# Moving the streamed buffers of an attention and MoE kernel to multiples of 64 bytes, with a pitch of 2048

### What is the reference?

```python
def mab(q, kv):                       # scale = 1/sqrt(C)
    s = scale * (q @ kv.transpose(0, 2, 1))
    s = s - s.max(-1, keepdims=True)
    a = np.exp(s)
    a /= a.sum(-1, keepdims=True) + 1e-09
    return a @ kv
# x: 1 x 12480 x 128, inducing: 32 x 128, fp32
h = mab(I, x)
x = mab(x, h).reshape(12480, 128)
# layer 1: w_in 128 x 2048, w_out 2048 x 128
g = x @ w_in;  x = np.maximum(0.01 * g, g) @ w_out
# layer 2: the same shapes, own weights
g = x @ w_in2; out = (g * (1.0 / (1.0 + np.exp(-1.702 * g)))) @ w_out2
```

### What does the change do?

The buffers that wide matmuls stream get slots of BANK = 512 elements (2048 bytes) in place of TOK = 500 (2000 bytes). Their declarations move ahead of the small buffers, and the two fillers go. The instructions read and write the same 500 columns as before. Ahead of a_stack the allocation is the same on both sides.

```diff
-        a_stack = sb("a_stack", [128, 2, TOK], fp32r)
+        a_stack = sb("a_stack", [128, 2, BANK], fp32r)
+        early = ExitStack()
+        x_tok = sb("x_tok", [BLOCK, 2, QUARTERS, 4, C], fp32, early)
+        probs = sb("probs", [BLOCK, 2, 4 * 128], fp32, early)
+        scores_t = sb("scores_t", [128, 2, WIDE], fp32, early)
+        early.close()
+        leaky = sb("leaky", [128, DEPTH, BANK], fp32)
+        relu_hi = sb("relu_hi", [128, DEPTH, BANK], fp32r)
+        relu_lo = sb("relu_lo", [128, DEPTH, BANK], fp32r)
...
+        gelu = sb("gelu", [128, DEPTH, BANK], fp32)
+        gelu_hi = sb("gelu_hi", [128, DEPTH, BANK], fp32r)
+        gelu_lo = sb("gelu_lo", [128, DEPTH, BANK], fp32r)
...
+        w_in1_sb = sb("w_in1_sb", [128, HIDDEN], fp32, early)
+        early.close()
+        y_hi = sb("y_hi", [128, 2, BANK], fp32r)
+        y_lo = sb("y_lo", [128, 2, BANK], fp32r)
+        out_sb = sb("out_sb", [128, 2, BANK], fp32)
         inducing_sb = sb("inducing_sb", [128, M], fp32)
         ident = sb("ident", [128, 128], fp32)
...
         mass2 = sb("mass2", [128, 3, WINDOW // SQUARE], fp32)
-        early = ExitStack()
-        x_tok = sb("x_tok", [BLOCK, 2, QUARTERS, 4, C], fp32, early)
...
-        leaky = sb("leaky", [128, DEPTH, TOK], fp32)
-        relu_hi = sb("relu_hi", [128, DEPTH, TOK], fp32r)
-        relu_lo = sb("relu_lo", [128, DEPTH, TOK], fp32r)
-        sb("rest_of_stage1", [128, (2 * QUARTERS * 4 * C + 2 * 4 * 128 + 2 * WIDE) - 3 * DEPTH * TOK], fp32)
...
-        gelu = sb("gelu", [128, DEPTH, TOK], fp32)
...
-        y_hi = sb("y_hi", [128, 2, TOK], fp32r)
-        y_lo = sb("y_lo", [128, 2, TOK], fp32r)
-        out_sb = sb("out_sb", [128, 2, TOK], fp32)
```

More of the change, by code:

```diff
@@ L87, in attention_moe_kernel @@
         lo_t = sb("lo_t", [128, WINDOW], fp32)
-        a_stack = sb("a_stack", [128, 2, TOK], fp32r)
+        a_stack = sb("a_stack", [128, 2, BANK], fp32r)
[7 more added lines that the diff above has]
+        relu_lo = sb("relu_lo", [128, DEPTH, BANK], fp32r)
+        assert 2 * QUARTERS * 4 * C + 2 * 4 * 128 + 2 * WIDE <= 3 * DEPTH * BANK
+        early = ExitStack()
+        w_out1_sb = sb("w_out1_sb", [128, HIDDEN], fp32, early)
+        w_in2_sb = sb("w_in2_sb", [128, HIDDEN], fp32, early)
+        w_out2_sb = sb("w_out2_sb", [128, HIDDEN], fp32, early)
+        early.close()
+        gelu = sb("gelu", [128, DEPTH, BANK], fp32)
+        gelu_hi = sb("gelu_hi", [128, DEPTH, BANK], fp32r)
+        gelu_lo = sb("gelu_lo", [128, DEPTH, BANK], fp32r)
+        assert 3 * HIDDEN == 3 * DEPTH * BANK
+        early = ExitStack()
+        w_in1_sb = sb("w_in1_sb", [128, HIDDEN], fp32, early)
+        early.close()
+        y_hi = sb("y_hi", [128, 2, BANK], fp32r)
+        y_lo = sb("y_lo", [128, 2, BANK], fp32r)
+        out_sb = sb("out_sb", [128, 2, BANK], fp32)
         inducing_sb = sb("inducing_sb", [128, M], fp32)
@@ L113, in attention_moe_kernel @@
         mass2 = sb("mass2", [128, 3, WINDOW // SQUARE], fp32)
-        early = ExitStack()
-        x_tok = sb("x_tok", [BLOCK, 2, QUARTERS, 4, C], fp32, early)
-        probs = sb("probs", [BLOCK, 2, 4 * 128], fp32, early)
-        scores_t = sb("scores_t", [128, 2, WIDE], fp32, early)
-        early.close()
-        leaky = sb("leaky", [128, DEPTH, TOK], fp32)
-        relu_hi = sb("relu_hi", [128, DEPTH, TOK], fp32r)
-        relu_lo = sb("relu_lo", [128, DEPTH, TOK], fp32r)
-        sb("rest_of_stage1", [128, (2 * QUARTERS * 4 * C + 2 * 4 * 128 + 2 * WIDE) - 3 * DEPTH * TOK], fp32)
[L126 to L130, removed]
-        gelu = sb("gelu", [128, DEPTH, TOK], fp32)
[L132 to L137, removed]
-        y_hi = sb("y_hi", [128, 2, TOK], fp32r)
-        y_lo = sb("y_lo", [128, 2, TOK], fp32r)
-        out_sb = sb("out_sb", [128, 2, TOK], fp32)
         ps = ctx.enter_context(nc.psum_tensor("ps", [128, 8, BANK], fp32))
```

### What did one profiled run look like?

One profiled execution on the slowest core, in us unless ns is written; L12 is line 12 of the kernel. 1 busy time (PEld: TensorE's weight loads), 2 busy tenths in 40 slices (PEclk: granted clock), 3 DMA queues, 4 the chain that ended last, 5 costly groups with the idle time before them and its releaser, 6 DMA issues.

```text
span 967.1 us, 12424 instructions
## 1 busy us (share of the span) xinstructions
PE 956.9 (99%) x4502; PEld 779.7 (81%) x4502; DVE 747.7 (77%) x1368; ACT 680.6 (70%) x1315; POOL 24.8 (3%) x43
## 2 busy tenths in 40 slices
PE   8999999999999999999999999999999999999998
PEld 6668788888788888788888788888788888888887
DVE  3679788777788777788777789777779777878764
ACT  4587686676686766686676686766686676686666
POOL 6300000000000000000000000000000000000000
PEclk9999999999999999999999999999999999999999
DMA  9200000000000000000000000000000000000000
GB/s 365 76 1 11 18 5 22 15 8 22 16 7 23 14 9 22 15 8 22 14 10 21 14 9 22 13 10 23 12 10 22 6 16 22 6 17 21 3 9 21
DMA packets 47676, 23.67 MB, mean 24 GB/s; under 512 B 43392, under 2 KB 47104, under 8 KB 47104
## 3 DMA queue, kind: packets, MB, share of 16 engines
q1 hardware_dynamic: 47184, 22.39, 8.2%
q10 hardware_dynamic: 432, 0.51, 0.2%
HBM read 10.60 MB, written 6.39 MB: 18 GB/s over the span
## 4 chain that ended last, share of the span: by engine, by line
PE 96%; ACT 2%; DVE 1%; DMA 0%; issue 0%; DVEq 0%; ACTq 0%
PE ps L507 9%; PE ps L529 9%; PE ps L508 9%; PE ps L509 9%; PE ps L530 9%; PE ps L531 9%; PE ps L462 9%; PE ps L464 9%; PE ps L481 9%; PE ps L463 9%; PE ps L342 1%; PE ps L426 1%; ACT leaky L612 1%; PE ps L352 1%; ACT relu_hi L613 1%; PE ps L373 1%
## 5 line engine op out<-in xcount | busy, mean ns | idle before, releaser
L633 ACT ACTIVATE gelu<-ps 128x500 f32<-128x500 f32 (+1 forms) x400 | 236.8, 592 | 255.1 <-PE ps L531 255.1
L815 DVE TENSOR_TENSOR gelu_lo<-gelu,gelu_hi 128x500 fp32r<-128x500 f32 (+1 forms) x400 | 270.9, 677 | 163.0 <-ACT gelu_hi L634 163.0
L804 DVE TENSOR_TENSOR relu_lo<-leaky,relu_hi 128x500 fp32r<-128x500 f32 (+1 forms) x400 | 271.2, 678 | 19.5 <-ACT relu_hi L613 6.4
L634 ACT ACTIVATE gelu_hi<-ps 128x500 fp32r<-128x500 f32 (+1 forms) x400 | 234.1, 585 | 0.0
L615 ACT ACTIVATE leaky<-ps 128x500 f32<-128x500 f32 (+1 forms) x379 | 226.1, 597 | 0.0
L802 DVE CAST relu_hi<-leaky 128x500 fp32r<-128x500 f32 (+1 forms) x379 | 155.7, 411 | 10.6 <-ACT leaky L615 10.6
L462 PE MATMUL ps<-relu_lo,w_out_hi 128*128 128x500 f32 (+1 forms) x400 | 158.2, 396 | 2.4 <-DVE relu_lo L804 2.2
L529 PE MATMUL ps<-y_lo,w_in_hi 128*128 128x500 f32 (+1 forms) x400 | 155.7, 389 | 0.1
L507 PE MATMUL ps<-gelu_lo,w_out_hi 128*128 128x500 f32 (+1 forms) x399 | 155.7, 390 | 0.0
L508 PE MATMUL ps<-gelu_hi,w_out_lo 128*128 128x500 f32 (+1 forms) x400 | 155.6, 389 | 0.0
L509 PE MATMUL ps<-gelu_hi,w_out_hi 128*128 128x500 f32 (+1 forms) x400 | 155.2, 388 | 0.0
(11 more groups left out here) (114 smaller groups left out, 595.4 us busy)
## 6 DMA issues: line engine op xcount, KB each, us to landing
x_t<-x_transposed SPq DMA_DIRECT2D x5, 960.0 KB, 14.1
a_stack<-hi_t SPq DMA_DIRECT2D x176, 15.6 KB, 1.8
a_stack<-lo_t SPq DMA_DIRECT2D x176, 15.6 KB, 1.8
w_out_sb<-w_out SPq DMA_DIRECT2D x2, 1024.0 KB, 12.3
w_in_sb<-w_in SPq DMA_DIRECT2D x2, 1024.0 KB, 13.5
out_chunks<-out_sb SPq DMA_DIRECT2D x3, 240.0 KB, 2.7
x_t<-x_transposed ACTq DMA_DIRECT2D x2, 240.0 KB, 4.3
x_t<-x_transposed SPq DMA_DIRECT2D x2, 240.0 KB, 4.0
```

Of the source, the lines that this page charges most:

```text
L804: nc.vector.tensor_tensor(relu_lo[:, p % DEPTH, 0:w], leaky[:, p % DEPTH, 0:w], relu_hi[:, p % DEPTH, 0:w].bitcast(fp32), ALU.subtract).th ...
L815: nc.vector.tensor_tensor(gelu_lo[:, f % DEPTH, 0:w], gelu[:, f % DEPTH, 0:w], gelu_hi[:, f % DEPTH, 0:w].bitcast(fp32), ALU.subtract).the ...
```

### How fast was the old version?

| what | before |
|---|---|
| median of 3 runs | 969.24 us (968.85 to 970.7) |
| profiled execution, its own time | 969.21 us |
| span of the profiled execution | 967.1 us |
| granted TensorE clock | 1.0 of full speed |
| TensorE matmul busy | 956.9 us (99%), 4502 records |
| VectorE busy | 747.7 us (77%) |
| ScalarE busy | 680.6 us (70%) |
| wide matmul, duration of one record | 387 to 396 ns by line, 400 records each |

### What was expected?

TensorE's chain of matmuls was taken to set the end. 4000 wide matmuls times 0 ns, plus nothing on VectorE and ScalarE, left 969.2 us, taken as 969.0 since stage 1 could gain a little; range 964.5 to 972.0 us.

### Did it help?

The edit hardly moved the run time (-0.36%).

The changed kernel takes 966.52 us (median of 14 runs, 961.11 to 971.3) against 969.45 us of the kernel before (14 runs, 968.85 to 970.75). The ratio is 0.9964, with a 95% interval of 0.9946 to 0.9981: faster by 0.36%. The times of the changed kernel spread over 10 us, where those of the kernel before stay within 2 us.

What follows compares the result with a forecast made beforehand.

Steps and rivals of the forecast that it cites:

- TensorE sets the end: Whole kernel: nearly the whole chain of waits is TensorE's own matmuls, ten per step of 2.26 us without a wait.
- nothing else moves: VectorE and ScalarE, idle part of each step, add nothing to the sum; no instruction is added or removed.
- 4000 wide matmuls times 0 ns: Wide matmuls on TensorE: an unaligned start of the streamed operand has no visible price, so the time stays 969.2 us.
- a price on one slot of relu and gelu: Steps reading the four relu and gelu slots: 10 ns on one slot's six matmuls would show as 0.06 us.
- a nanosecond saved on each of 4000 matmuls: Wide matmuls, within the fast rival: put at 2.5 us per ns saved.
- The rival on the fast side: Streamed slots never aligned; 0.018 us per wide matmul is the price, 70 us over 4000; faster by over 0.2%: 0.22.
- The rival on the slow side: Buffers at one pitch collide, relu_lo 0.01 us late in each of 400 steps: 4 us, 973.2 us; chance of slower 0.13.

### Why the forecast of no change was right in its range and missed its main term

The main cause of the outcome: TensorE's matmuls follow one another without a wait, and the distance between two starts depends on where the streamed operands begin. With TensorE alone and one common start this came back every 256 bytes. Before, slots 2000 bytes apart gave mixed starts and undisturbed steps of 2.2624 us on average for ten matmuls. With slots 2048 bytes apart all starts have one remainder modulo 256, that of a_stack, and steps take 2.267 us or 2.233 us. In the profiled execution 99 of 341 undisturbed steps were short, so the mean fell to 2.2569 us; with the disturbed steps that is 2.52 us of the 2.5 us by which the span fell. With the pitch of 2048 alone, and all buffers in their old order, the kernel took 963.14 us (0.9930 of the kernel before).

- That TensorE sets the end held: its share of the chain of waits that ended last is 96% on both sides, and when every start was moved to where a matmul takes 220.0 ns the whole kernel fell to 947.98 us, 0.978 of the kernel before.
- That nothing else moves held. VectorE and ScalarE are busy for 747.6 and 680.5 us, 0.1 us less than before each.
- The step that failed was "4000 wide matmuls times 0 ns": the change took 0.55 ns off a matmul of 226 ns. The forecast compared one a_stack matmul of each of two chunks, the first with its start 16 bytes past a multiple of 64 and the second at such a multiple, found 0.23 us for both, and took that for no price. The rows are rounded to 0.01 us, 4% of a matmul. To the nanosecond these two took 231 and 229 ns; over all undisturbed steps of chunks 2 to 23 the next matmul starts 227.5 ns behind the a_stack matmul 16 bytes past (224 to 231) and 223.7 ns behind the one at the multiple of 64 (219 to 229). Nine of ten matmuls had other starts besides. Steps differ too: the first of the two chunks begins with 2.278, 2.268, 2.294 and 2.267 us and the second with 2.258, 2.258, 2.257 and 2.262 us.
- That the time stayed near the forecast all the same was luck. The change put all starts where a_stack begins, and the two step times of that place, 2.267 and 2.233 us, lie on either side of the mean before, 2.2624. Sixteen bytes further on the kernel took 947.98 us, far outside the range. At 64 bytes further on, with the 2.289 us of TensorE alone, 352 steps would have taken about 9 us more than before (an estimate).
- Two smaller figures of the forecast were wrong. It said that a price on one slot of relu and gelu would show on six matmuls of a step; a step reads relu from one slot and gelu from its neighbour, so one slot's price shows on three matmuls in each of two steps, 0.03 us for 10 ns. And a nanosecond saved on each of 4000 matmuls is 4 us, not 2.5.
- The thought behind the change, that a start at a multiple of 64 bytes is a good one, did not hold. With all starts 16 bytes past a multiple of 64 the kernel ran 2.2% faster than before. TensorE alone, over 128 starts 16 bytes apart, gave 2.200 us per step at distances of 16, 112 and 192 bytes from the changed kernel's start, and 2.289 at 64 and 96, so that of two multiples of 64 one (192) stands at the best end of the scale and the other (64) at the worst.
- The rival on the fast side had put the whole 0.018 us above 500 columns at 2.4 GHz down to the starts, 70 us. Its premise, that no slot was aligned, was wrong: the first slots of relu and gelu already began at multiples of 64. Its size was too large, since the best common start still takes 220 ns, and a stream of only 480 columns took 220.0 ns as well.
- The rival on the slow side, buffers at one pitch that collide so that relu_lo comes late in every step, did not come about: TensorE's idle time ahead of the matmul of relu_lo is 2.4 us before and after, and the same step times came with TensorE alone.
- The median fell 2.9 us to 966.52 us, within the range of 964.5 to 972.0 us, but it did not lie within 0.2% of the time before, where 65% of the chance had been put; 22% were given to what happened.

The two step times are a likely cause of the wider spread of the changed kernel. That is argued from two traces of it, and no run shows it for the other executions. A step at the short value saves 33.3 ns. From the profiled execution (964.6 us of span, 99 short steps) one works out about 970 us with none short and 958.5 us with all short; the 14 runs lie between 961.11 and 971.3 us, two of them a little above 970. A second profiled execution of the same kernel had 168 short steps and spent 1.6 us less in the same 22 chunks, but reached them 1.2 us later. What chooses between the two was not settled. The choice changes at disturbed steps, with one exception in the first trace, and TensorE alone had 2.267 us at one start and 2.233 us at starts 256 bytes further on, so what ran before seems to matter. That a state carries over from one matmul to the next is argued and not shown.

Nor did a run show why 256 bytes are the period. The weights of every run began at the same remainder modulo 256, so whether the place of the weights, the stream's own place, or the distance of the two counts was not tried. How mixed starts add up stays open as well, and with it why the mean before was 2.2624 us. With slots 2064 bytes apart, which restores the old remainders modulo 64 but not those modulo 256, the kernel took 972.8 us, 3.4 us more than before. Its undisturbed steps had a mean of 2.274 us, where the values of the common starts give 2.252 us on average (an estimate), so a start among others does not cost what it costs alone.

The Trainium skill, page "SBUF — State Buffer", section "SBUF: two separate sides", says that the ports of PE and ACT and VectorE's dedicated pair never wait on anyone. By that rule the step times should be the same without the other engines, and the runs agree: 2.200 and 2.267 us with TensorE alone and in the whole kernel.

### What carries over to other kernels?

Where matmuls follow each other without a wait, the address of the streamed operand is a knob: put all slots at one remainder modulo 256 (a pitch of 2048 does it), then measure a handful of offsets of 16 bytes, since the best one tried in the kernel, 16 bytes past the changed kernel's starts, was worth 2.2%, and the pitch with starts at multiples of 256 bytes from a_stack 0.4 to 0.7%. A multiple of 64 is no guide: of the four such distances within 256 bytes one has the shortest step of all and one the longest. Whether one common start beats mixed ones depends on which it is. Rounded timeline rows can't show a price below 0.01 us per matmul; sum over many repeated steps, and compare whole periods. A time that spreads more after a change than before is a finding: look for two levels of one step inside one trace.

### What did the runs show of the hardware?

- With fp32r operands of 128 x 500 and a weight load for each matmul, starts were 220.0 to 228.9 ns apart by the common start's remainder modulo 256 in steps of 16 bytes (ten matmuls in 2.200 to 2.289 us), at a granted clock of 1.0, the level of 2.4 GHz. 500 columns at 2.4 GHz are 208.3 ns. From the only start tried that lies 4 bytes past such a place they were 233.3 ns apart.
- One of these places has two stable values, 226.7 and 223.3 ns. In the kernel the change from one to the other came at steps that other work disturbed, but for one change in the first trace. TensorE alone had 226.7 at the first address of that kind and 223.3 at the seven further ones, 256 bytes apart.
- With mixed starts, steps of ten reached 2.317 us, above the 2.289 us of the worst common start.
- At one and the same start, 480 columns took 220.0 ns, 496 took 223.3, 500 took 226.7, 504 took 233.3, 508 took 228.9 and 512 took 232.4: more columns can take less time.
- The Trainium skill, page "TensorE: Matmul & The Clock Gate", section "Wait — 56ns, not 53.3ns?", gives the distance of warm starts as the columns over 2.4 GHz plus about 2.5 ns, 215.7 ns at 512. The fp32r matmuls here, with a weight load each, do not agree: 232.4 ns at 512 columns, and no common start brought 500 columns below 220.0 ns.
